# Up projections of ten feed-forward blocks as 2x2 block products by Strassen's scheme, with attention ahead of them

## What was changed

Tokens are now taken in two blocks of 768 (`b`), and hidden units in 256 (`f`), so there are 80 steps of seven products. Each operand of an up projection is cut into 2x2 blocks: `x` into two halves of 384 tokens by two halves of 256 features, the weights into two halves of 256 features by two of 128 hidden units. The seven operands of each side (three blocks and four sums) are made and split into high and low parts, for `x` once per layer (`turn_x`), for the weights once per 256 hidden units (`split_up`). A product is six matmuls of 384 columns. Its results are added up partly in PSUM, partly through `part` in SBUF on ScalarE and VectorE. The down tiles take six matmuls of 512 columns each in two alternating banks, and each is added to `acc` in every step. All attention but the end of its last tile stands ahead of the experts. The gate logits are float32 matmuls with `x` as the stationary operand. The diff, cut:

```diff
+    steps = []
+    for x in range(NX):
+        if x in (NE - 1, NE):
+            steps += [(x, f, b) for b in range(B) for f in range(FQ)]
+        else:
+            steps += [(x, f, b) for f in range(FQ) for b in range(B)]
...
+            plan.append(("P", n, 1))
+            fill()
+            spot(True)
+            plan.append(("P", n, 5))
+            fill()
+            tile(0)
+            spot(False)
+            plan.append(("P", n, 2))
+            fill()
+            tile(1)
+            plan.append(("parts", n, 0))
+            spot(True)
+            plan.append(("P", n, 6))
+            fill()
+            tile(2)
+            plan.append(("P", n, 7))
+            spot(False)
+            tile(3)
+            plan.append(("parts", n, 3))
+            fill()
+            plan.append(("P", n, 3))
+            fill()
+            tile(4)
+            plan.append(("parts", n, 1))
+            spot(True)
+            plan.append(("P", n, 4))
+            tile(5)
+            plan.append(("parts", n, 2))
+            spot(False)
+            plan.extend(work)
+        for t in range(QT):
+            plan.append(("D", STEPS - 1, t))
+
+    plan_experts(plan_attention())
...
-        Y_BANKS, H_BANK, SCRATCH, O_BANK = (0, 1, 2, 3), 4, (5, 6), 7
+        Y_BANKS, Z_BANK, W_BANK, SCRATCH, D_BANKS, O_BANK = (0, 1), 2, 3, (4, 5), (6, 7), 7
...
+            operands = {1: (0, 0), 2: (1, 1), 3: (6, 2), 4: (2, 6), 5: (3, 3), 6: (4, 4), 7: (5, 5)}
+
+            def product(n, j):
...
+                dst = bank[{5: Z_BANK, 3: Z_BANK, 2: W_BANK}.get(j, Y_BANKS[n % 2])]
+                a, m = operands[j]
+                first = j in (1, 5, 2)
+                for c in range(2):
+                    for p, (w, moving) in enumerate(((up_hi, x_hi[b]), (up_hi, x_lo[b]), (up_lo, x_hi[b]))):
+                        i = raw.matmul(dst[:, 0:N], w[:, a, c, :], moving[:, m, c, :],
+                                       start=(first and c == 0 and p == 0), stop=(c == 1 and p == 2),
+                                       skip_group_check=True)
+                i.then_inc(pe_p, 1)
+
+            def down(s, t):
...
+                if d >= 2:
+                    by_act, count = added[d - 2]
+                    e.wait_ge(act_y if by_act else dve_y, count)
...
+                for j in range(2):
+                    for p, (hid, w) in enumerate(((hi, dn_hi), (hi, dn_lo), (lo, dn_hi))):
+                        ins = raw.matmul(bank[D_BANKS[d % 2]][:, :], hid[:, 2 * j + half, cut], w[:, j, :],
+                                         start=(j == 0 and p == 0), stop=(j == 1 and p == 2))
+                ins.then_inc(pe_d, 1)
...
+            def take_part(n, j):
+
+                at, src = {1: (0, Y_BANKS[n % 2]), 5: (1, Z_BANK), 6: (2, Y_BANKS[n % 2])}[j]
...
+                raw.activation(part[at][:, :], bank[src][:, 0:N], ACT.Copy).then_inc(act_part, 1)
...
+            def add_part(n, j):
+
+                at, src, count = {2: (0, W_BANK, 1), 7: (1, Y_BANKS[n % 2], 2), 3: (2, Z_BANK, 3)}[j]
+                e.wait_ge(act_part, 3 * n + count)
+                e.wait_ge(pe_p, p_n(n, j))
+                raw.tensor_tensor(part[at][:, :], bank[src][:, 0:N], part[at][:, :], ALU.add).then_inc(dve_part, 1)
```

More of the change, by code:

```diff
@@ L17 @@
 BANK = 512
-BT = 4
 SINKS = 16
@@ L56, in build @@
     NK = 3
[L57 to L61, removed]
     KB = S - BANK
-    assert (DM, TB, H * D, FE % P, F2 % FE, D) == (BANK, BANK, BANK, 0, 0, 64)
+    HALF = QT // 2
+    N = HALF * P
+    NPAIR = B * HALF
+    assert (DM, H * D, FE % (2 * P), F2 % FE, D, QT % 2, NC) == (BANK, BANK, 0, 0, 64, 0, 4)
     SCALE = float(D) ** -0.5
-    def at(s):
-        e, r = divmod(s, NB * FS)
-        return (e, *divmod(r, FS))
+    steps = []
[4 more added lines that the diff above has]
+            steps += [(x, f, b) for f in range(FQ) for b in range(B)]
+    STEPS = len(steps)
+    wid, wids, last_step = [], [], {}
+    for n, (x, f, b) in enumerate(steps):
+        if not wids or wids[-1] != (x, f):
+            wids.append((x, f))
+        wid.append(len(wids) - 1)
+        last_step[len(wids) - 1] = n
+    NW = len(wids)
+    SQ0 = steps.index((NE, 0, 0))
+    PRODUCTS = (1, 5, 2, 6, 7, 3, 4)
+    BLOCKS = (0, 3, 1, 2)
+    TILES = tuple(range(HALF, QT)) + tuple(range(HALF))
+    last_up = {(x, b): n for n, (x, f, b) in enumerate(steps)}
     def attention_order():
@@ L75, in attention_order @@
         for T in range(NT):
+            b, i = divmod(T, QT)
             for g in range(NG):
@@ L117, in put @@
[L117 to L133, removed]
-        plan.append(("mixed",))
[L135 to L207, removed]
-                for _ in range(2):
[L209 to L215, removed]
@@ L217, in build, with plan_attention @@
-    make_plan()
+                    if i >= HALF:
+                        ends = [(("turn_x", 0, b, i - HALF),)]
+                        late = [(("logits", b, i - HALF),)]
+        for j in range(4):
+            order.insert(40 + 5 * j, (("split_up", 0, j),))
+        for j in range(2):
+            order.insert(60 + 5 * j, (("split_dn", 0, j),))
+        order.insert(70, (("load_up", 1), ("load_dn", 1)))
+        return order, pending + ends + late
+    plan = []
+    def plan_attention():
+        plan.extend([("prep_q", 0), ("prep_k", 0), ("load_qk", 1), ("load_v", 1), ("load_sinks", 0), ("load_gate",),
+                     ("load_v", 2), ("load_up", 0), ("load_dn", 0), ("general",)])
+        order, rest = attention_order()
+        for piece in order:
+            plan.extend(piece)
+        plan.append(("mixed",))
+        return rest
@@ new lines, in plan_experts, with fill, tile, spot @@
+    def plan_experts(rest):
+        pieces = [(("gate_a",),), (("gate_b",),)]
+        for r in range(SINKHORN):
+            pieces += [(("gate_rows", r),), (("gate_columns", r),)]
+        for n, (x, f, b) in enumerate(steps):
+            work = []
+            if n == 1:
+                work += [("split_up", 1, j) for j in range(4)] + [("load_up", 2)]
+                work += [("split_dn", 1, j) for j in range(2)] + [("load_dn", 2)]
+            if n and last_step[wid[n - 1]] == n - 1 and wid[n - 1] + 2 < NW:
+                w = wid[n - 1] + 2
+                work += [("split_up", w, j) for j in range(4)] + [("load_up", w + 1)]
+            if n >= 2 and last_step[wid[n - 2]] == n - 2 and wid[n - 2] + 2 < NW:
+                w = wid[n - 2] + 2
+                work += [("split_dn", w, j) for j in range(2)] + [("load_dn", w + 1)]
+            if n >= 2:
+                x0, f0, b0 = steps[n - 2]
+                if x0 == 0 and f0 == FQ - 1:
+                    plan.append(("scale_first", b0))
+                if x0 == NE - 1 and f0 == FQ - 1:
+                    pieces += [(("turn_x", 1, b0, i),) for i in range(HALF)]
+            def fill():
+                if work:
+                    plan.append(work.pop(0))
+            def tile(t):
+                if n:
+                    plan.append(("D", n - 1, t))
+            def spot(main):
+                for _ in range(2):
+                    if rest:
+                        plan.extend(rest.pop(0))
+                if main and n and pieces:
+                    plan.extend(pieces.pop(0))
+            plan.append(("P", n, 1))
[30 more added lines that the diff above has]
+            plan.append(("D", STEPS - 1, t))
@@ L235, in sg_n, with x_n, p_n, part_n @@
         return NG * (b * (QT - 2) + i - 2) + g + 1
[L237 to L247, removed]
+    def x_n(layer, b, i):
+        return (layer * B + b) * HALF + i + 1
+    def p_n(n, j):
+        return 7 * n + PRODUCTS.index(j) + 1
+    def part_n(n, k):
+        return 4 * n + BLOCKS.index(k) + 1
+    def d_n(n, t):
+        return QT * n + t + 1
+    added, ahead = [], []
+    counts, newest = [0, 0], {}
+    for d in range(QT * STEPS):
+        n, t = divmod(d, QT)
+        T = steps[n][2] * QT + TILES[t]
+        by_act = steps[n][0] in (0, NE) and steps[n][1] == 0
+        counts[by_act] += 1
+        added.append((by_act, counts[by_act]))
+        ahead.append(newest.get(T))
+        newest[T] = d
+    def last_add(x, T):
+        return max(QT * n + TILES.index(T % QT) for n, (x0, _, b) in enumerate(steps) if x0 == x and b == T // QT)
     def width(T):
@@ L333, in build @@
         late = ExitStack()
[L334 to L337, removed]
+        part = [sb(f"part{i}", [P, N], F32, late) for i in range(3)]
+        hid_hi = [sb("hid_hi0", [P, 4, N], F32R, late)]
+        hid_lo = [sb("hid_lo0", [P, 4, N], F32R, late)]
+        assert 3 * N + 8 * N <= 3 * H * D + 2 * HP * P + 2 * HP * NQ
+        part.append(sb("part3", [P, N], F32, late))
+        hid_hi.append(sb("hid_hi1", [P, 4, N], F32R, late))
+        hid_lo.append(sb("hid_lo1", [P, 4, N], F32R, late))
+        wslot.append(slot(1, late))
         late.close()
@@ L426, in place_scratch @@
                     first_use.update({b: release(s) for b, s in held.items()})
```

(136 more changed lines are left out.)

458 lines of the change are left out of this document (206 added, 252 removed).

## What the kernel has to compute

```python
# attention: q, k, v are [2, 8, 768, 64]; 4 sink keys, window 128
keep = is_sink | in_window
a = softmax(where(keep, q @ k.T / sqrt(64), -1e9))
x = (a @ v) as [1536, 512]

# mixture: w_gate [512, 8], w1 [8, 512, 1024], w2 [8, 1024, 512]
P = exp(logits - logits.max())           # logits = x @ w_gate
for _ in range(8):
    P /= P.sum(1, keepdims=True) + 1e-09
    P /= P.sum(0, keepdims=True) + 1e-09
    P *= N / E
for e in range(E):
    out += P[:, e:e + 1] * (maximum(x @ w1[e], 0) @ w2[e])

# feed-forward: w_in [512, 2048], w_out [2048, 512]
r = maximum(out @ w_in, 0)
return (r * r) @ w_out
```

## Where the time went without the edit

| | |
|---|---|
| time, median of 3 | 1496.0 us |
| profiled execution, its time | 1495.05 us |
| profiled execution, its span | 1493.2 us |
| TensorE matmul busy (PE) | 1461.1 us, 98% |
| TensorE weight load busy (PEld) | 1181.0 us, 79% |
| VectorE (DVE) | 392.1 us, 26% |
| ScalarE (ACT) | 357.3 us, 24% |
| GpSimd (POOL) | 248.8 us, 17% |
| chain that ended last: up matmuls (L632), down matmuls (L658) | 44%, 43% |
| granted TensorE clock | 1.00 of full speed |

### Its profile

The page is one execution under the profiler, slowest core; times in us unless marked ns, Lnnn a source line. Parts: engine busy times, 40 slices in busy tenths (PEclk is TensorE's granted clock), DMA queues, the critical chain, the costliest instruction groups (busy, mean ns, idle before and its releaser), DMA issues.

```text
span 1493.2 us, 16335 instructions
## 1 busy us (share of the span) xinstructions
PE 1461.1 (98%) x6787; PEld 1181.0 (79%) x6787; DVE 392.1 (26%) x785; ACT 357.3 (24%) x745; POOL 248.8 (17%) x216
## 2 busy tenths in 40 slices
PE   5999999999999999999999999999999999999999
PEld 4666667778888888888888888888888888888887
DVE  5534332621221121122112112211222213222332
ACT  4543332320131121113112111311211232233221
POOL 4221000670040022004002200400220041011000
PEclk9999999999999999999999999999999999999999
DMA  6322110310030011003001100300110020000000
GB/s 152 92 78 44 24 27 0 113 57 1 0 99 14 0 57 57 1 1 99 14 0 57 57 1 2 98 15 0 57 57 1 1 85 29 1 15 0 29 26 32
DMA packets 94336, 55.74 MB, mean 37 GB/s; under 512 B 41520, under 2 KB 82480, under 8 KB 94256
## 3 DMA queue, kind: packets, MB, share of 16 engines
q1 hardware_dynamic: 94256, 54.62, 12.3%
HBM read 51.46 MB, written 3.15 MB: 37 GB/s over the span
## 4 chain that ended last, share of the span: by engine, by line
PE 94%; DVE 2%; ACT 2%; issue 1%; POOL 0%; DVEq 0%
PE bank L632 44%; PE bank L658 43%; PE bank L585 3%; PE bank L558 2%; PE bank L533 1%; PE bank L567 1%; ACT prob L794 1%; PE bank L593 1%; DVE pT L1015 1%; PE bank L603 1%; ACT hid_hi L768 0%; DVE hid_lo L926 0%; DVE gate L963 0%; DVE prob L1006 0%; DVE tok_sum L959 0%
## 5 line engine op out<-in xcount | busy, mean ns | idle before, releaser
L632 PE MATMUL bank<-x_hi,up_hi 128*128 128x512 f32 x960 | 376.5, 392 | 0.8 <-issue 0.5
L632 PE MATMUL bank<-x_hi,up_lo 128*128 128x512 f32 x960 | 376.4, 392 | 0.0
L658 PE MATMUL bank<-dn_hi,hid_lo 128*128 128x512 f32 x960 | 376.4, 392 | 0.0
L632 PE MATMUL bank<-x_lo,up_hi 128*128 128x512 f32 x960 | 376.3, 392 | 0.0
L658 PE MATMUL bank<-dn_lo,hid_hi 128*128 128x512 f32 x960 | 375.9, 392 | 0.0
L658 PE MATMUL bank<-dn_hi,hid_hi 128*128 128x512 f32 x960 | 375.7, 391 | 0.0
L926 DVE SCALAR_TENSOR_TENSOR hid_lo<-bank,hid_hi 128x512 fp32r<-128x512 f32 x192 | 132.8, 692 | 770.0 <-ACT hid_hi L768 770.0
L768 ACT ACTIVATE hid_hi<-bank 128x512 fp32r<-128x512 f32 x192 | 114.8, 598 | 813.8 <-PE bank L632 813.8
L1144 POOL TENSOR_TENSOR up_lo<-up_raw,up_hi 128x512 fp32r<-128x512 f32 x80 | 103.5, 1294 | 949.5 <-ACT up_hi L829 949.5
L632 PEld LDWEIGHTS bank<-x_hi,up_hi 128*128 128x128 f32 x960 | 180.3, 188 | 40.0 <-issue 4.1
L658 PEld LDWEIGHTS bank<-dn_lo,hid_hi 128*128 128x128 f32 x960 | 180.2, 188 | 38.4 <-issue 2.4
(11 more groups left out here) (104 smaller groups left out, 626.5 us busy)
## 6 DMA issues: line engine op xcount, KB each, us to landing
up_raw<-in_moe_w SPq DMA_DIRECT2D x64, 256.0 KB, 2.9
dn_raw<-in_moe_w SPq DMA_DIRECT2D x64, 256.0 KB, 3.1
up_raw<-in_moe_w_in SPq DMA_DIRECT2D x16, 256.0 KB, 2.7
dn_raw<-in_moe_w_out SPq DMA_DIRECT2D x16, 256.0 KB, 3.0
q_raw<-in_q SPq DMA_DIRECT2D x12, 256.0 KB, 4.2
k_raw<-in_k SPq DMA_DIRECT2D x12, 256.0 KB, 3.1
v_t<-in_v SPq DMA_DIRECT2D x12, 256.0 KB, 3.2
out<-acc SPq DMA_DIRECT2D x12, 256.0 KB, 2.1
```

What stands on the lines that cost most here:

```text
L632: i = raw.matmul(bank[H_BANK][:, :], w[:, c, :], moving[:, c, tb * TB:(tb + 1) * TB], start=(n == 0), stop=(n == 3 * NC - 1))
L658: i = raw.matmul(bank[Y][:, :], hid[:, t * P:(t + 1) * P], w[:, :], start=(f == 0 and m == 0), stop=(f == FS - 1 and m == 2))
```

## A guess before measuring

TensorE was taken to bound the kernel from about 300 us on. 155 until the first product, 10 hand-over, 581 up and 651 down matmuls, plus small terms and a few us of stalls, gave 1418 us, between 1402 and 1455.

## Timing with the edit

Slower: a run takes 0.65% more time than it did.

| | time, median | ratio to before, 95% interval |
|---|---|---|
| before | 1495.7 us | |
| changed | 1510.3 us (1505.7 to 1511.5, 4 runs) | 1.0065, 1.0038 to 1.0092 |

The account below looks back on a forecast made before the run.

Parts of the forecast that it names:

- seven products of 384 columns for eight: Up projections: 80 steps of 42 matmuls of 384 columns, 581 us, replace 2880 of 512 columns, 651 us: 70 us less.
- until the first product: Start and attention ahead of the experts: 65 us until the first projection plus eight tiles of 11.3 us, 155 us.
- sums of `x` and hand-over: New operand sums on ScalarE and VectorE and an imperfect hand-over to the first step: perhaps 10 us.
- transposes of the second layer: Second layer's transposes, a small term of the sum: 6 us.
- gates and the first gate's scaling: Gates and logits, one small term of the sum: 5 us.
- The products' price: Up products: an estimated 173 ns per matmul of 384 columns, 7.3 us a step.
- Weight loads: Stationary loads should not stop the gain: 188 ns in the record, but 116 ns each for 16 loads in attention.
- The down matmuls: Down projections: the change leaves the 2880 matmuls of 512 columns as they are, 226 ns each, 651 us.
- So it moves rather than grows: Attention, no longer between expert matmuls, costs little: a tile ahead of the experts takes 11.3 us, almost all TensorE work.
- A few us of stalls: Last term of the sum, for stalls anywhere in the kernel: a few us.
- The way to the other side that was named: Slower (chance 0.05): loads hold products to 188 ns, 50 us more, and 0.4 us more waits in each step: 1500 us.

## Review

### Why the prediction was wrong

Forecast were 1418 us, with seven products of 384 columns for eight as a gain of 70 us and nothing else of weight; measured were 1510.3 us against 1495.7 us before. The gain in the steps came, and more than that was lost to TensorE's waits and to the half clock after them. There are 80 steps (0 to 79), eight to a block; blocks 0 to 7 are the experts, 8 and 9 the two halves of the squared layer. The kernel before, timed again beside the other kernels, took 1495.7 to 1499.4 us, so differences between two kernels are given by their medians and by their ratios to it. The terms:

| term | forecast | measured in the trace |
|---|---|---|
| until the first product | 155 us | 179.7 us |
| sums of `x` and hand-over, beyond the matmuls of steps 0 and 1 | 10 us | 20.7 us |
| 80 steps | 1232 us (15.4 each) | 1251 us (15.64 each) |
| steps 61 to 73 (of 0 to 79) beyond 15.64 us each (transposes of the second layer, waits, clock) | 6 us | 48 us |
| gates and the first gate's scaling, steps 2 to 8 | 5 us, the logits with them | 6 us, the logits not in them |

- **The products' price was right.** An up matmul of 384 columns was put at 173 ns against 226 ns for 512; the trace has 1.04 us for six of them, 173 ns. Weight loads did not hold them: 190 ns a load in the record, and yet 173 ns from matmul to matmul.
- **The down matmuls were put at 226 ns and take 231.5**, 1.39 us for the six of a tile. That and a few ns in the products make 0.24 us a step, 19 us in all. A kernel with the tiles in pairs, half as many changes between 384 and 512 columns, had the same step of 15.64 us, so the number of changes alone does not set it; the cause is open.
- **"So it moves rather than grows" was the failed step for attention.** It took the 11.3 us of a tile from the kernel before, where a tile's `x` costs ScalarE one copy and VectorE one subtraction. In the changed kernel six ScalarE copies and six VectorE operations follow each other for a pair of tiles, 4.2 us of ScalarE in one piece, and tiles that carry them take 20 us. Busy shares would have let it pass; the order in which a single queue does its work did not. These 20 us hold the wait, the logits and the half clock too. A kernel that does this work behind the sink values of the next tile had its waits in other places and took 1514.1 us; one that makes the sums for 8 of 128 tokens had the four long waits, 12.4 us, cut to 6.8 us.
- **The logits were put too low.** They were forecast at 5 us together with the gates. Their matmuls alone take 19.2 us in the trace, 1.95 us for a pair of tiles at full clock and 3.1 to 3.6 us in the slower stretches, and all but the last pair's stand ahead of the first product:

```profile
L623 PE MATMUL bank<-wg,x_raw 128*128 128x8 f32 x96 | 19.2, 338 | 3.2 <-DVE x_lo L997 2.7 <-ACT x_raw L788 0.5
```

  With a quarter of these matmuls left the kernel took 1499.8 us, 10 us less by the medians and 7 us by the ratios to the kernel before.
- **The clock was not in the sum at all.** It was 1.00 throughout the trace before. Here it averaged 0.74 from 60 to 100 us, a stretch with two waits of 3 us and two pairs' logits. Filling four waits of about 3 us with transposes whose results nobody reads, and changing nothing else, took 12 us off by the medians, 11 us by the ratios (1498.1 us). The Trainium skill, in "TensorE: Matmul & The Clock Gate", section "HAM oscillation — how this bites in real kernels", describes a kernel that waits for DMA between bursts of matmuls and starts each burst at half rate; this trace agrees, for a wait on ScalarE, with a product of step 65 behind a 3.35 us wait at 320 ns a matmul instead of 173:

```profile
1239.67 0.69 PE L658 MATMUL bank<-x_hi,up_hi 128*128 128x384 f32 x1 [3.35 <-ACT part L829]
1240.16 0.52 PE L658 MATMUL bank<-x_lo,up_hi 128*128 128x384 f32 x1
1240.48 0.52 PE L658 MATMUL bank<-x_hi,up_lo 128*128 128x384 f32 x1
```

- **"A few us of stalls" was the largest error, and decides the sign.** Per step VectorE was rightly forecast at about half busy (51 us in 100), and in the steady steps it held nothing. But in the last expert and the first half of the squared layer each weight serves one step, so the down weights' split is due soon after that step's products, and it stood last in ScalarE's order, behind the last hidden values. TensorE waited ten times for it, 20.5 us, once in the last expert and nine times from the squared layer's second step on, with half clock behind some of the waits. With these two splits moved forward in the order, and nothing else, the kernel took 1479.4 us, 1.2% faster than before (ratio 0.9860 to 0.9905). This alone is 31 us by the medians and 27 us by the ratios, and makes the difference between slower and faster. The two traces differ by 34.4 us: 28.6 us in steps 61 to 73, the rest until the first product, where the order of work is the same and the clock took another course.
- **The way to the other side that was named was not the one taken.** It had the loads hold the products to 188 ns and waits of 0.4 us in every step. The waits were few and long instead: more than half a microsecond in 13 of the 80 steps, and ahead of them.

The main cause of the measured outcome is therefore that TensorE, which takes its work in order, waited for freshly made operands, and ran at half clock behind many of these waits; the largest piece, and enough to turn faster into slower, is the down weights' late split, 27 to 31 us. Outside the steps the kernel before spent 190 us (1495.7 less 80 x 16.32) and the changed kernel 259 us (1510.3 less 80 x 15.64), 69 us more, against 54 us saved in the steps. Above the forecast stand 25 us until the first product, 11 us at the hand-over and 42 us around the start of the squared layer. Of the last, those 27 to 31 us are shown by the kernel with the splits moved forward; in the first two, 11 to 12 us of the clock by the one with filled waits, and 7 to 10 us by the one with a quarter of the logits' matmuls. The rest of the first two, and the 19 us beyond 15.64 us a step that steps 61 to 73 keep with the splits moved, are read from the traces and were not taken apart further.

### What to carry to other kernels

A scheme that saves matmuls pays with operands that must be made. What TensorE waited for here was a long piece of such work in one engine's order (4.2 us of ScalarE), and that engine's busy share, under half, didn't show it. When the loop order changes for some blocks, look at how many steps are left between a weight's preparation and its use: a split that had a whole step of slack had hardly any where a weight served one step. Price a long wait of TensorE together with the half clock that may follow.

### What the runs showed of the hardware

- From 60 to 210 us the windows lose to the clock (length times what the granted clock lacks to 1, in three stretches, added up) 28 us in the changed kernel, where TensorE had waited four times 3 us; 24 and 28 us in two other kernels with the same front; 29 us with these waits cut to 1.5 to 1.9 us by smaller sums of `x`, the logits still behind them; 15 us with the waits filled by transposes, where what stood ahead of five of six falls was 16 records of gate logit matmuls of 8 columns, with at most 0.46 us of wait in one piece; 31 us with a quarter of these matmuls and the waits kept (its slowest execution); 10 us with a quarter of them and filled waits; and nothing before, whose longest wait there is 1.6 us and whose logits are matmuls of 512 columns. Half the wait, with the logits kept, did not halve the price.
- In the whole trace of the changed kernel, from 60 us on, nine of eleven waits of TensorE of more than 2.2 us were followed by half clock, which began during the wait or within 1.5 us of its end; of the seven waits of 1.8 to 2.0 us in steps 67 to 73, one was.
- The Trainium skill, in "TensorE: Matmul & The Clock Gate", section "Terms", puts the penalty of throttled time at that time multiplied by what the ratio lacks to 1. The filled waits agree: 13 us less by that sum, 12 us less by the median times, 11 us by the ratios.
- After six matmuls of 384 columns, six of 512 take 1.39 us, not 1.36, the same to within 2 ns in every steady step; with twelve of 512 in a row the second six take 1.37 us, but the first product behind them takes 1.07 us instead of 1.04, and the step comes out the same.
